# Attention scores as one product per head, and another order of TensorE's work in the first chunk

## What was changed

The keys are packed without the zeros, two heads on opposite halves of the partitions, and every head gets products of its own on its 64 partitions, 128 columns each, into two PSUM banks; the turned probabilities take the rest of those banks. The split of q and k covers 448 columns where it covered 704. In the first chunk PE takes the values of group G-1, the scores of G+2, then the turning of G, and DVE's list is reordered to match; GpSimd makes the low part of group 1 that DVE made. The heads of a group stand in another order, so the values of slots 0 and 1 now go to the lower half of the output partitions and 2 and 3 to the upper. The mask is stored for two heads.

```diff
--- before.py
+++ after.py
@@ -34,8 +34,9 @@
 MASKED = -(2.0 ** 100)
 
 K_OFF = HG // 2 * QP
-V_OFF = K_OFF + HG * P
+V_OFF = K_OFF + HG // 2 * P
 PACK = V_OFF + HG * DH
+T_OFF = HG // 2 * P
 AHEAD = 4
 
 NF = FF // P
@@ -112,7 +113,7 @@
         qk_hi = sb("qk_hi", [P, V_OFF], F32R, phase1)
         probs = sb("probs", [QP, HG, P], F32, phase1)
         probsT = sb("probsT", [P, HG * QP], F32, phase1)
-        mask_sb = sb("mask_sb", [QP, KINDS, P], F32, phase1)
+        mask_sb = sb("mask_sb", [QP, KINDS, HG // 2 * P], F32, phase1)
         tri_sb = sb("tri_sb", [P, 2, P], F32, phase1)
         gate_sb = sb("gate_sb", [P, KD, 2 * NE], F32, phase1)
         neg_max = sb("neg_max", [QP, 2, HG], F32, phase1)
@@ -147,8 +148,8 @@
         phase2.close()
 
         ps_h = [ctx.enter_context(nc.psum_tensor(f"ps_h{i}", [P, 512], F32)) for i in range(2)]
-        ps_s = ctx.enter_context(nc.psum_tensor("ps_s", [P, HG, P], F32))
-        ps_p = ctx.enter_context(nc.psum_tensor("ps_p", [P, 512], F32))
+
+        ps_s = ctx.enter_context(nc.psum_tensor("ps_s", [P, 2, 512], F32))
         misc = ctx.enter_context(nc.psum_tensor("misc", [P, 512], F32))
         acc = [ctx.enter_context(nc.psum_tensor(f"acc{i}", [P, 512], F32)) for i in range(3)]
 
@@ -337,9 +338,11 @@
                     pe.wait_ge(masked, G)
                 for pair in range(HG // 2):
                     for q, k in ((hi, hi), (hi, lo), (lo, hi)):
-                        mm = pe.matmul(ps_s[0:QP, 2 * pair:2 * pair + 2, :], q[:, pair * QP:(pair + 1) * QP],
-                                       k[:, K_OFF + 2 * pair * P:K_OFF + 2 * (pair + 1) * P].rearrange("d (h k) -> d h k", h=2),
-                                       start=(q is hi and k is hi), stop=(q is lo), skip_group_check=True)
+                        for odd in range(2):
+                            d = slice(odd * DH, (odd + 1) * DH)
+                            mm = pe.matmul(ps_s[0:QP, odd, pair * P:(pair + 1) * P], q[d, pair * QP:(pair + 1) * QP],
+                                           k[d, K_OFF + pair * P:K_OFF + (pair + 1) * P],
+                                           start=(q is hi and k is hi), stop=(q is lo), skip_group_check=True)
                 mm.then_inc(scores_ready, 1)
 
             def turn_probs(G):
@@ -347,13 +350,14 @@
                 if G > 0:
                     pe.wait_ge(probsT_copied, G)
                 for h in range(HG):
-                    mm = pe.transpose(ps_p[:, h * QP:(h + 1) * QP], probs_place(G)[:, h, :], ident[0:QP, 0:QP])
+                    at = T_OFF + h % 2 * QP
+                    mm = pe.transpose(ps_s[:, h // 2, at:at + QP], probs_place(G)[:, h, :], ident[0:QP, 0:QP])
                 mm.then_inc(probsT_full, 1)
 
             def values(G, bank):
                 pe.wait_ge(probsT_copied, G + 1)
                 for h in range(HG):
-                    at, j = h % 2 * DH, h // 2
+                    at, j = h // 2 * DH, h % 2
                     mm = pe.matmul(bank[at:at + DH, j * P:j * P + QP],
                                    group_place(qkv, w_loaded, G)[:, V_OFF + h * DH:V_OFF + (h + 1) * DH],
                                    probsT[:, h * QP:(h + 1) * QP], start=True, stop=True, skip_group_check=True)
@@ -449,13 +453,15 @@
             scores(0)
             scores(1)
             pe.wait_ge(first_in, 16 * 2)
-            for G in range(NG):
-                turn_probs(G)
+            for G in range(NG + 1):
+                if G > 0:
+                    if G > 2:
+                        pe.wait_ge(xlo_done, G - 2)
+                    values(G - 1, acc[(G - 1) % 2])
                 if G + 2 <= NG:
                     scores(G + 2)
-                if G >= 2:
-                    pe.wait_ge(xlo_done, G - 1)
-                values(G, acc[G % 2])
+                if G < NG:
+                    turn_probs(G)
             pe.wait_ge(consts_in, 16 * 3)
             for c in range(NCHUNK):
                 round_(c)
@@ -463,7 +469,7 @@
                 gemm2(last, f)
 
             pe.wait_ge(ranks_read, last)
-            spare = [misc, ps_p, ps_s[:, :, :].rearrange("p h k -> p (h k)")]
+            spare = [misc, ps_s[:, 0, :], ps_s[:, 1, :]]
             for t in range(NT):
                 turn_rows(last, t, spare[t])
             pe.wait_ge(g_done, NCHUNK * NF)
@@ -665,7 +671,7 @@
             w1_hi(0)
             for t in range(NT):
                 copy_rows(last, t)
-            for t, bank in enumerate([misc, ps_p, ps_s[:, :, :].rearrange("p h k -> p (h k)")]):
+            for t, bank in enumerate([misc, ps_s[:, 0, :], ps_s[:, 1, :]]):
                 copy_x2T(last, t, bank)
             soft(last)
             w2_hi(0)
@@ -698,8 +704,9 @@
             def mask_scores(G):
                 dve.wait_ge(scores_ready, G + 1)
                 m = mask_of(G)
-                nc.vector.scalar_tensor_tensor(out=probs_place(G), in0=ps_s[0:QP, :, :], scalar=SCALE,
-                                               in1=mask_sb[:, m:m + 1, :].to_broadcast([QP, HG, P]),
+                nc.vector.scalar_tensor_tensor(out=probs_place(G).rearrange("q (o j) k -> q o (j k)", o=2),
+                                               in0=ps_s[0:QP, :, 0:T_OFF], scalar=SCALE,
+                                               in1=mask_sb[:, m:m + 1, :].to_broadcast([QP, 2, HG // 2 * P]),
                                                op0=ALU.mult, op1=ALU.add).then_inc(masked, 1)
                 dve.wait_ge(masked, G + 1)
                 nc.vector.tensor_reduce(neg_max[:, G % 2, :], probs_place(G), AX.X, ALU.max, negate=True
@@ -718,7 +725,7 @@
 
             def copy_probsT(G):
                 dve.wait_ge(probsT_full, G + 1)
-                nc.vector.tensor_copy(probsT[:, :], ps_p[:, 0:HG * QP]).then_inc(probsT_copied, 1)
+                nc.vector.tensor_copy(probsT[:, :].rearrange("k (o n) -> k o n", o=2), ps_s[:, :, T_OFF:T_OFF + HG // 2 * QP]).then_inc(probsT_copied, 1)
 
             def split_x(G, bank):
                 par, g = G // NG % 2, G % NG
@@ -859,19 +866,22 @@
             nc.vector.memset(rows[:, :, D:ROW], 0.0).then_inc(zeroed, 1)
             dve.wait_ge(zeroed, 4)
             dve.wait_ge(first_in, 16 * 2)
-            for G in range(2):
-                dve.wait_ge(qk_hi_done, G + 1)
-                nc.vector.tensor_tensor(stage_lo[:, G, 0:V_OFF], qkv[:, G, 0:V_OFF], hi_place(G).bitcast(F32), ALU.subtract
-                                        ).then_inc(qk_lo_done, 1)
+            dve.wait_ge(qk_hi_done, 1)
+            nc.vector.tensor_tensor(stage_lo[:, 0, 0:V_OFF], qkv[:, 0, 0:V_OFF], hi_place(0).bitcast(F32), ALU.subtract
+                                    ).then_inc(qk_lo_done, 1)
             mask_scores(0)
-            mask_scores(1)
-            normalise(0)
             for G in range(NG):
-                copy_probsT(G)
-                if G + 2 <= NG:
-                    mask_scores(G + 2)
-                normalise(G + 1)
-                split_x(G, acc[G % 2])
+                if G > 0:
+                    copy_probsT(G - 1)
+                if G + 1 < NG:
+                    mask_scores(G + 1)
+                normalise(G)
+                if G > 0:
+                    split_x(G - 1, acc[(G - 1) % 2])
+            copy_probsT(NG - 1)
+            mask_scores(NG)
+            split_x(NG - 1, acc[(NG - 1) % 2])
+            normalise(NG)
             dve.wait_ge(consts_in, 16 * 3)
             nc.vector.tensor_copy(ids[:, :], smalls[:, 2 * NT * NE:2 * NT * NE + NT]).then_inc(zeroed, 1)
             dve.wait_ge(zeroed, 5)
@@ -1028,7 +1038,8 @@
                     if c > 0 and st == RANKS_AT + 1:
                         dispatch(c - 1)
 
-            pool.wait_ge(qk_lo_done, 2)
+            pool.wait_ge(qk_lo_done, 1)
+            subtract_qk(1)
             for G in range(2, NG + 2):
                 subtract_qk(G)
                 if G - 2 < W_EARLY:
@@ -1103,11 +1114,13 @@
                 kt = qt[0] + DIL * (col - WINDOW)
                 k_seq = np.full(P, q_seq[0])
         there = kt >= 0
-        for h in range(HG):
-            lo = (h % 2) * DH
-            pack[G, lo:lo + DH, h // 2 * QP:(h // 2 + 1) * QP] = q[q_seq, h0 + h, qt].T
-            pack[G, lo:lo + DH, K_OFF + h * P + col[there]] = k[k_seq[there], h0 + h, kt[there]]
-            pack[G, col[there], V_OFF + h * DH:V_OFF + (h + 1) * DH] = v[k_seq[there], h0 + h, kt[there]]
+        for s in range(HG):
+
+            odd, j = s // 2, s % 2
+            h, d = h0 + 2 * j + odd, slice(odd * DH, (odd + 1) * DH)
+            pack[G, d, j * QP:(j + 1) * QP] = q[q_seq, h, qt].T
+            pack[G, d, K_OFF + j * P + col[there]] = k[k_seq[there], h, kt[there]]
+            pack[G, col[there], V_OFF + s * DH:V_OFF + (s + 1) * DH] = v[k_seq[there], h, kt[there]]
     return pack.reshape(-1, PACK)
 
 
@@ -1115,7 +1128,7 @@
     p, c = np.arange(QP)[:, None], np.arange(P)[None, :]
     seen = (c > p) & (c <= p + WINDOW)
```

(2 more changed lines are left out.)

## What the kernel has to compute

```python
# attention, B=4, H=8, S=576, head size 64, float32
scores = (q @ k.T) / sqrt(64)
# heads 0-3: 32 keys back; heads 4-7: every 4th of 128 keys back
scores = where(mask, scores, -1e9)
attn = exp(scores - max); attn = attn / (sum(attn) + 1e-9)
x = (attn @ v)                       # as 2304 tokens x 512
# a dense MLP, 512 -> 2048 -> 512
h = x @ w_in
x = (h * tanh(softplus(h))) @ w_out
# 8 experts, the best one for each token, 512 -> 1024 -> 512
logits = x @ w_gate; e = argmax(logits)
out = softmax(logits)[e] * sigmoid(x @ w_output_gate)[e] \
      * (relu(x @ w1[e]) @ w2[e])
```

## Baseline

| what | value |
|---|---|
| time, median of 3 (lowest to highest) | 891.71 us (889.99 to 893.33) |
| the profiled execution: time, span | 892.42 us, 890.6 us |
| PE busy, whole span | 808.3 us (91%) |
| DVE, ACT, POOL busy | 578.9, 418.4, 328.3 us |
| PE busy, 20 to 40 us (first chunk's attention) | 12.08 us of 20 |
| PE busy, 340 to 450 us (a later chunk) | 106.62 us of 110 |
| granted TensorE clock, 0 to 60 us and 230 to 560 us | 1.00 |
| GpSimd's split of q and k, 128x704 (L1003) | 41 times, 1702 ns each |
| chain of waits, share of the span, of PE at ps_s L340 | 5% |
| the same, of DVE at probs L715 | 4% |

### One profiled run, no edit

The page is one execution under the profiler, slowest core; times in us unless marked ns, Lnnn a source line. Parts: engine busy times, 40 slices in busy tenths (PEclk is TensorE's granted clock), DMA queues, the critical chain, the costliest instruction groups (busy, mean ns, idle before and its releaser), DMA issues.

```text
span 890.6 us, 13081 instructions
## 1 busy us (share of the span) xinstructions
PE 808.3 (91%) x4386; PEld 688.1 (77%) x4387; DVE 578.9 (65%) x1139; ACT 418.4 (47%) x946; POOL 328.3 (37%) x234
## 2 busy tenths in 40 slices
PE   3677878999999999999999999965999999999995
PEld 2566767888788878887888899954888888888884
DVE  5766676666866686668666733435757667767843
ACT  5446655665666566655665655461221111322100
POOL 4436664333433343334333322344150432542300
PEclk9998899999999999999999999986999999999998
DMA  9750111111211121112110020034835436636110
GB/s 333 255 196 22 45 30 38 45 45 45 81 45 48 42 81 46 49 41 81 45 57 12 36 95 0 37 108 161 292 109 183 155 105 212 209 99 223 36 48 24
DMA packets 33457, 84.88 MB, mean 95 GB/s; under 512 B 3744, under 2 KB 4544, under 8 KB 33408
## 3 DMA queue, kind: packets, MB, share of 16 engines
q1 hardware_dynamic: 18064, 42.52, 14.6%
q10 hardware_dynamic: 12224, 31.46, 10.3%
q0 software_dynamic: 3120, 10.26, 3.0%
HBM read 71.86 MB, written 12.37 MB: 95 GB/s over the span
## 4 chain that ended last, share of the span: by engine, by line
PE 81%; DVE 12%; ACT 3%; issue 2%; DMA 1%; POOL 1%; SPq 0%; DVEq 0%; POOLq 0%; ACTq 0%
PE ps_h L373 22%; PE acc L388 17%; PE ps_h L488 14%; PE acc L507 13%; PE ps_s L340 5%; DVE probs L715 4%; PE ps_p L350 3%; DVE sums_eps L711 2%; PE misc L357 2%; PE acc L496 2%; DVE u_sb L743 2%; PE misc L403 1%; PE misc L479 1%; PE misc L396 1%; ACT probs L595 1%
## 5 line engine op out<-in xcount | busy, mean ns | idle before, releaser
L1008 POOL TENSOR_TENSOR g_lo<-u_sb,g_hi 128x384 fp32r<-128x384 f32 x96 | 97.2, 1012 | 314.9 <-DVE g_hi L754 314.8
L602 ACT ACTIVATE u_sb<-u_sb 128x384 f32<-128x384 f32 x96 | 50.4, 525 | 197.9 <-DVE u_sb L743 197.9
L373 PE MATMUL ps_h<-xT_hi,w_hi 128*128 128x384 f32 x384 | 136.9, 357 | 2.3 <-DVE xT_lo L737 2.3
L373 PE MATMUL ps_h<-xT_lo,w_hi 128*128 128x384 f32 x384 | 132.7, 346 | 0.0
L373 PE MATMUL ps_h<-xT_hi,w_lo 128*128 128x384 f32 x384 | 132.6, 345 | 0.0
L743 DVE TENSOR_SCALAR u_sb<-ps_h 128x384 f32<-128x384 f32 x96 | 53.5, 557 | 102.1 <-PE ps_h L373 102.1
L388 PE MATMUL acc<-w_hi,g_hi 128*128 128x512 f32 x288 | 115.0, 399 | 2.1 <-ACT rows L614 1.2
L388 PE MATMUL acc<-w_hi,g_lo 128*128 128x512 f32 x288 | 113.5, 394 | 0.0
L388 PE MATMUL acc<-w_lo,g_hi 128*128 128x512 f32 x288 | 112.8, 392 | 0.0
L1045 POOL TENSOR_TENSOR w_lo<-stage,w_hi 128x1024 f32 (+1 forms) x32 | 75.7, 2396 | 35.0 <-ACT w_hi L556 25.3
L556 ACT ACTIVATE w_hi<-stage 128x1024 f32 (+1 forms) x32 | 31.5, 1048 | 113.4 <-issue 95.3
(11 more groups left out here) (163 smaller groups left out, 1738.6 us busy)
## 6 DMA issues: line engine op xcount, KB each, us to landing
stage<-in_pack SPq DMA_DIRECT2D x44, 480.0 KB, 3.4
stage<-in_w ACTq DMA_DIRECT2D x32, 512.0 KB, 5.9
stage_w<-in_w ACTq DMA_DIRECT2D x28, 512.0 KB, 4.2
x_row<-dispatched_x SPq DMA_DIRECT2D x22, 258.0 KB, 2.7
w_loaded<-in_w_in SPq DMA_DIRECT2D x8, 512.0 KB, 7.6
w_loaded<-in_w_out SPq DMA_DIRECT2D x8, 512.0 KB, 4.5
dispatched_x<-x2T SPq DMA_DIRECT2D x8, 258.0 KB, 5.0
stage_w<-in_w SPq DMA_DIRECT2D x4, 512.0 KB, 7.0
```

The lines of the kernel that those rows point to most:

```text
L373: mm = pe.matmul(ps_h[f % 2][:, 0:CHUNK], w[:, o:o + P], x[:, c % 2, k, :], start=(k == 0 and w is w_hi and x is xT_hi), stop=(k == KD - 1 ...
L602: nc.scalar.activation(u, u, ACT.Exp).then_inc(u_ready, 1)
L1008: nc.gpsimd.tensor_tensor(g_lo[:, n % RING, :], u_sb[:, n % RING, :], g_hi[:, n % RING, :].bitcast(F32), ALU.subtract).then_inc(g_lo_done, 1)
```

## A guess before measuring

It took a chain of waits between PE and DVE to bound the first chunk's attention, and a full PE the later chunks. The terms summed as -7 - 7.5 + 2 - 1.5 = -14 us, so 878 us, range 864 to 905.

## Timing with the edit

The kernel now needs 2.8% less time.

The changed kernel takes 864.57 us (median of 4, 862.46 to 869.25), that of before in the same comparison 891.06 us (889.99 to 893.33): 26.5 us less, ratio 0.972 (95% interval 0.9688 to 0.9751). The profiled execution has a span of 862.5 us where that of before had 890.6.

A forecast was written before the change was run, and what follows sets the result against it.

The forecast's parts named there:

- Less contention on DVE, 1 to 2 us back: Later chunks: DVE meets less contention while it normalises, giving 1 to 2 us back, entered in the sum as -1.5 us.
- The order takes 2.19 us a group off the chain and puts 1.49 in, some 5.5 us; 7 with the smaller packs.: First chunk's attention: turning and scores leave the chain, DVE's copy and values split enter; with smaller packs about -7 us.
- Twelve products at 0.60 us for six at 0.79, -7.5 us.: Later chunks' scores on PE: twelve 128-column products replace six of 256, 0.19 us less for 39 groups, -7.5 us.
- The values lose their alternation between column halves, +2 us.: Later chunks' values on PE: losing the alternation may cost 0.05 us a group, +2 us.
- The other side: products of only 128 columns at a quarter of the pace, 904 us.: Later chunks' scores: 128-column rounded float32 products four times slower, +20 us against -8, about 904 us; slower 0.22.

## Afterwards

### Why the direction was right and the size was not

The forecast was 878 us with a range of 864 to 905 us; measured were 864.6 us. The direction held, and the range held by 0.6 us, which is luck: the largest term brought almost nothing, and the smallest brought most of the gain. The sum was 14 us and the gain 26.5 us. Of its four terms one was near (the first chunk's attention), two came to almost nothing (the scores' products, the values), and one was over ten times too small.

**The main cause.** The narrower packs carry most of it. Dropping the zeros cuts the split of q and k from 704 to 448 columns on ScalarE (0.78 to 0.56 us) and GpSimd (1.70 to 1.15 us). With the zeros put back and all else changed the kernel took 887.3 us against 864.6: 22.8 us (the kernels before beside them took 890.6 and 891.1). With only those two splits narrow, from the second chunk on, in the otherwise old kernel (its loads as large as before, part of the scores computed from other keys), it took 872.1 us, 18.5 us less than the kernel before beside it (890.6). Of these, 12.9 us lie in the first chunk's MLP.

**How 0.8 us off two engines become 18.** In the first chunk's MLP two things followed. DVE's small addition no longer stood 0.8 us behind GpSimd. And PE's wait for DVE before it turned the probabilities shrank from 2.3 to 1.5 us; after the longer wait the granted clock mostly fell to 1.2 GHz and the turning and the next twelve MLP products took 4.1 us, after the shorter one it mostly stayed at 2.4 GHz and they took 2.7. Of 14.1 us for a group 11.8 are left. In the three groups of the stage in which the clock was up in both kernels only 0.7 us each came. That the wait has a part in the fall is shown: in the old kernel, with products whose result nobody reads put into it and DVE as slow as ever, the clock stayed up and the kernel took 886.0 us, 5.9 us less than the kernel before beside it. It isn't the whole condition, since the clock also stayed up after some waits of 2.3 to 2.7 us. A small step mattered: in the old kernel with GpSimd's split narrow alone PE waited 1.8 us, the clock fell in five groups, and the kernel took 882.7 us, 9.2 less than the kernel before beside it; with ScalarE's copy 0.22 us shorter as well it waited 1.6 us, the clock stayed up in five of six groups, and it took 872.1, 18.5 less. In the later chunks PE's idle time fell from 2.6 to 1.0 us a chunk by the same narrowing.

**"Less contention on DVE, 1 to 2 us back": the step that failed.** The term named the right mechanism with the wrong object and size. It looked at the normalising itself, which did not get faster at all (2.6 us in both), and not at what DVE's delay did to PE, though the profile of the kernel before showed a lower granted clock in the first chunk's MLP (8 tenths in two of its slices, 9 in those of the later chunks). With 18.5 us measured for the narrow splits and 1.5 us in the sum, the term was mis-sized about twelvefold.

**"The order takes 2.19 us a group off the chain and puts 1.49 in, some 5.5 us; 7 with the smaller packs."** Measured 7.9 us, and 0.8 us a group (4.69 to 3.87). The size was right, two of the parts weren't: the turning stayed on the chain, and the split of the values did not enter it, since it runs while PE turns; that these errors (0.9 us each) cancelled is luck. The order alone starts the MLP 4.6 us earlier. With order and products changed and the zeros kept it was 4.5 us, so the remaining 3.4 us come with the narrower packs. The wide split is on the chain of waits of the kernel with the order alone (0.69 us on ScalarE, then 1.69 on GpSimd); what part of the 3.4 us the smaller loads have wasn't tried. Timed, the order alone is worth 0.45% (0.14 to 0.75%).

**"Twelve products at 0.60 us for six at 0.79, -7.5 us."** The block itself came out at 0.66 us, but 0.11 us are paid at the next product, the first on all rows again. Net 0.02 us a group, under 1 us for 39. The forecast priced the block and not its edge. With order and products together, zeros kept, the kernel took 0.9964 of before, with the order alone 0.9955.

**"The values lose their alternation between column halves, +2 us."** Eight instructions took 0.48 us before and after. Nothing.

**The other side: products of only 128 columns at a quarter of the pace, 904 us.** It didn't happen: a pair took 0.085 us, where one product of 256 columns had taken 0.117.

**The end of the kernel.** 3.3 of the 28.1 us between the two profiled executions lie behind the last attention group, where hardly anything was changed. In the eight kernels profiled that part follows the granted clock of 40 us at the way into the experts: 377.7 and 377.9 us at 0.79, 379.7 and 380.5 at 0.74, 381.1 (twice) and 381.7 at 0.70, 384.5 at 0.66. The kernel before was at 0.70, the one after at 0.79. What sets that clock wasn't tried, so these 3.3 us are not counted to the change.

### What to carry to other kernels

Ask of every short instruction of a side engine what stands behind it, and of every wait of TensorE whether its clock survives it: a few tenths of a microsecond on ScalarE or GpSimd can decide whether the next microseconds run at half the clock. Price a new form of product with the edges of its block, from the product before to the second one after. When two engines share a resource, the moment at which each asks counts as much as how long each holds it.

### What the runs showed of the hardware

- The granted clock of TensorE fell in the first chunk's MLP after waits of 1.8 to 1.9 us (five times in a row, in the old kernel with GpSimd's split narrow alone) and stayed up after waits of 1.5 to 1.7 us (five times each in the changed kernel and in the old one with both splits narrow), with MLP work around them in all. It did not fall after every longer wait: in the kernel before, after 2.4 us at 128.7 us, the twelve products took 2.1 us, and with GpSimd's split narrow alone it stayed up after 2.7 us at 70.3 us.
- It also fell with PE never idle. In the kernel after, 24 gate products of 16 columns (2.6 us) were followed by nine MLP products that started 0.43 us apart instead of 0.23, and the group took 14.3 us instead of 12.7, in three of the four later chunks. That takes back 1.6 us each time. It happened in two to four of the four chunks in each of the four kernels with narrow packs or splits, and in none in the four with wide ones; why is open.
- Two products of 128 columns on the two halves of the rows and in two PSUM banks took 0.085 us together, more than half of the 0.117 us that one of 256 columns on all rows took. The Trainium skill, "TensorE: Matmul & The Clock Gate", section "The mechanism" of packing small products, has such products start about 4 ns apart and last hardly longer than one; here only part of that came, with 96 columns of weights to load for each. The first product on all rows behind such a block took 0.34 us to the next start instead of 0.23.
- A normalising on DVE of 96x512 float32 took 0.70 us alone and 2.6 us when GpSimd had begun a 128x1024 subtraction 0.3 us earlier; when DVE's had begun 0.4 us ahead of it, GpSimd's took 2.85 us instead of 2.4. A small addition on DVE, 96x4, took 0.90 us instead of 0.09 and ended with GpSimd's split.
